# Blanking four slots' first rows ahead, and loading the fourth slot's rows before the padding fills

### What does this kernel compute?

```python
x = attention(q, k, v)                     # 1536 tokens x 512, window 96 plus 8 global keys
e_idx = np.argmax(x @ w_gate, axis=1)      # one of 8 experts for each token
for e in range(8):
    mask = e_idx == e
    h = np.maximum(x[mask] @ w1[e], 0.0)   # 512 -> 1024
    out[mask] = gate_w[mask, None] * eom[mask, e, None] * (h @ w2[e])
result = ((out @ w_a) * (out @ w_b)) @ w_out   # 512 -> 1536 -> 512
```

### What does the change do?

`EARLY_SLOTS` goes from 3 to 4, so ten blocks of 128 rows are zeroed before the scatter instead of six. They get one semaphore for each tile index, and GpSimd waits for tile t's before it goes on from tile t to the next, instead of for all of them after tile 0; the last three blocks are issued within tiles 0 and 1 of its scatter loop. The loads of the first weights move from steps 9, 10, 11 to 10 and 11. On SyncE the load of slot 3's rows goes ahead of all its fills, and the first store ahead of the fills of experts 0 to 3; the fill of expert 3 no longer goes ahead of the others.

```diff
-EARLY_SLOTS = 3
+EARLY_SLOTS = 4
...
-        s_blank = sem("first_rows_blank")
+        s_blank = [sem(f"rows_of_slot{i}_blank") for i in range(EARLY_SLOTS)]
...
             sp.wait_ge(s_tag, 1)
             load_slot(2, slot_x, s_sx)
             n = sp.value_load(table[0:1, 2 * SLOTS:2 * SLOTS + 1], min_val=E, max_val=MAX_SLOTS)
+            sp.wait_ge(s_tag, 3)
+            load_slot(3, slot_x, s_sx)
             sp.wait_ge(s_padi, 1)
-            pad_rows(sp, EARLY_SLOTS)
             sp.wait_ge(s_sx1, 16)
-            sp.wait_ge(s_sx, 32)
+            sp.wait_ge(s_sx, 48)
+            sp.wait_ge(s_yc, 1)
+            store_slot(0)
             for e in range(EARLY_SLOTS):
                 pad_rows(sp, e)
             for e in range(E):
                 sp.wait_ge(s_pads[e], 16)
-            sp.wait_ge(s_tag, 3)
-            load_slot(3, slot_x, s_sx)
-            sp.wait_ge(s_yc, 1)
-            store_slot(0)
...
-            early_rows = [e * REGION + i * P for e in range(EARLY_SLOTS) for i in range(EARLY_SLOTS - e)]
+            def blank(e, i):
+                row = e * REGION + i * P
+                pool.dma_start(x_sorted[row:row + P, :], zeros[:]).then_inc(s_blank[i], 16)
             pool.wait_ge(s_const, 6)
             for j in range(1, 12):
                 pool.wait_ge(s_qkdone, j)
-                if j in (1, 2, 3, 6, 7, 8):
-                    row = early_rows[(1, 2, 3, 6, 7, 8).index(j)]
-                    pool.dma_start(x_sorted[row:row + P, :], zeros[:]).then_inc(s_blank, 16)
-                for i in {9: (0,), 10: (1,), 11: (2, 3)}.get(j, ()):
+                for e, i in {1: ((0, 0),), 2: ((1, 0),), 3: ((2, 0),), 6: ((3, 0),), 7: ((0, 1),), 8: ((1, 1),),
+                             9: ((2, 1),)}.get(j, ()):
+                    blank(e, i)
+                for i in {10: (0, 1), 11: (2, 3)}.get(j, ()):
                     load_quarter(0, i)
...
                 place(t, t % 2)
-                if t == 0:
-                    pool.wait_ge(s_blank, 16 * EARLY_SLOTS * (EARLY_SLOTS + 1) // 2)
+                for e, i in {0: ((0, 2), (1, 2)), 1: ((0, 3),)}.get(t, ()):
+                    blank(e, i)
+                if t < EARLY_SLOTS:
+                    pool.wait_ge(s_blank[t], 16 * (EARLY_SLOTS - t))
```

### What did one profiled run look like?

How to read it: one execution, slowest core, us unless ns; L and a number is a source line. 1 busy time by engine, 2 the same in 40 slices (tenths; PEclk the granted TensorE clock), 3 DMA queues, 4 the chain that set the end, 5 groups by cost and what they waited for, 6 DMA issues and landing times.

```text
span 619.6 us, 10691 instructions
## 1 busy us (share of the span) xinstructions
PE 595.1 (96%) x3210; PEld 482.9 (78%) x3211; DVE 366.8 (59%) x852; ACT 290.5 (47%) x590; POOL 102.3 (17%) x203
## 2 busy tenths in 40 slices
PE   8989999987999999999899999999999999999995
PEld 6767666865888888888787888888888888888884
DVE  6778888884454644556515611188577777775320
ACT  3878878545455645656435422254323322331321
POOL 6334343620000010001300511000200000000102
PEclk9999999999999999999899999999999999999998
DMA  7999899567458557655940411201221112100011
GB/s 231 250 329 268 210 275 265 190 221 282 176 176 305 181 185 252 209 201 184 365 170 28 137 35 35 68 2 34 103 68 36 35 34 69 34 1 0 31 38 69
DMA packets 39175, 89.52 MB, mean 144 GB/s; under 512 B 3296, under 2 KB 14688, under 8 KB 38752
## 3 DMA queue, kind: packets, MB, share of 16 engines
q0 software_dynamic: 13552, 55.09, 25.5%
q1 hardware_dynamic: 25584, 33.94, 19.1%
HBM read 71.66 MB, written 17.36 MB: 144 GB/s over the span
## 4 chain that ended last, share of the span: by engine, by line
PE 75%; DVE 8%; DMA 6%; ACT 4%; issue 3%; SPq 1%; POOL 1%; ACTq 0%; POOLq 0%; DVEq 0%
PE wide L936 18%; PE wide L716 8%; PE wide L718 8%; PE wide L717 8%; PE bank L716 8%; PE bank L718 7%; PE bank L717 7%; DVE score L1352 3%; DMA k_sb<-k_in 2%; ACT prob L1031 2%; DMA x_sorted<-zeros 2%; PE wide L818 2%; DMA raw<-wab_in 2%; DMA slot_x<-x_sorted 1%; PE wide L755 1%
## 5 line engine op out<-in xcount | busy, mean ns | idle before, releaser
L936 PE MATMUL wide<-x_op,w_op 128*128 128x512 f32 x504 | 118.1, 389 | 0.0
L936 PEld LDWEIGHTS wide<-x_op,w_op 128*128 128x128 f32 x504 | 94.6, 188 | 19.6
L1437 DVE TENSOR_TENSOR wbuf<-raw,wbuf 128x2048 f32 (+1 forms) x36 | 80.9, 2288 | 35.4 <-ACT wbuf L1054 35.4
L1054 ACT ACTIVATE wbuf<-raw 128x2048 f32 (+1 forms) x36 | 67.0, 1907 | 18.0 <-issue 7.7
L1173 ACT ACTIVATE prod_s<-prod 128x512 fp32r<-128x512 f32 x24 | 15.3, 637 | 92.6 <-DVE prod L1637 74.0
L1031 ACT ACTIVATE prob<-score,negmax 128x256 f32<-128x256 f32 x96 | 47.8, 501 | 21.2 <-DVE negmax L1352 21.2
L716 PE MATMUL wide<-wbuf,slot_xT 128*128 (+1 forms) x128 | 52.2, 408 | 3.5 <-DVE slot_xT L1445 2.2
L716 PE MATMUL bank<-wbuf,slot_hT 128*128 (+1 forms) x128 | 52.6, 411 | 0.9 <-DVE slot_hT L1480 0.5
L1450 DVE TENSOR_TENSOR slot_hT<-wide,slot_hT 128x1024 fp32r<-128x1024 f32 x15 | 18.4, 1224 | 58.4 <-ACT slot_hT L1076 58.4
L718 PE MATMUL wide<-wbuf,slot_xT 128*128 (+1 forms) x128 | 50.6, 396 | 0.0
L718 PE MATMUL bank<-wbuf,slot_hT 128*128 (+1 forms) x128 | 50.6, 395 | 0.0
(11 more groups left out here) (230 smaller groups left out, 1263.7 us busy)
## 6 DMA issues: line engine op xcount, KB each, us to landing
raw<-w_in POOLq DMA_DIRECT2D x12, 2048.0 KB, 9.4
raw<-w_in POOLq DMA_DIRECT2D x16, 512.0 KB, 6.5
raw<-wab_in POOLq DMA_DIRECT2D x3, 2048.0 KB, 9.9
w_raw<-wab_in SPq DMA_DIRECT2D x12, 512.0 KB, 3.5
k_sb<-k_in SPq DMA_DIRECT2D x12, 448.0 KB, 6.4
slot_x<-x_sorted SPq DMA_DIRECT2D x17, 257.0 KB, 2.8
y_sorted<-slot_y SPq DMA_DIRECT2D x16, 257.0 KB, 6.2
y_sorted<-zeros SPq DMA_DIRECT2D x12, 257.0 KB, 5.2
```

The source lines that it names most:

```text
L936: last = nc.tensor.matmul(bank, w[left], t[right], start=fresh and not (k or left or right), stop=done and k == 1 and left == 1, skip_grou ...
L1054: nc.scalar.activation(dst, src if len(dst.shape) == 2 else src.unsqueeze(1), ACT.Copy).then_inc(s_hi[m], 1)
L1437: last = V.tensor_tensor(low[..., o:o + PART], src if len(hi.shape) == 2 else src.unsqueeze(1), hi, ALU.subtract)
```

### What were the times without the change?

| | |
|---|---|
| median of three runs | 618.72 us |
| profiled execution, its own time | 621.26 us |
| span of its profile | 619.6 us |
| mean granted TensorE clock | 0.992 |
| PE busy | 595.1 us (96%) |
| DVE busy | 366.8 us (59%) |
| ACT busy | 290.5 us (47%) |
| POOL busy | 102.3 us (17%) |

### What was predicted before the run?

TensorE, busy 96% of the span, was taken to bound the kernel. Removing slot 3's wait and slow restart, 3.6 + 1.45 = 5.05 us, less 0.5, gave 4.5 us: 618.7 to 614.2 us, range 611.5 to 617.8.

### Faster or slower?

The kernel now needs 1.4% more time.

The changed kernel takes 626.91 us, the median of four runs (625.68 to 628.67), against 618.06 us before, which now is the median of four runs too (616.41 to 620.65): a ratio of 1.0143, 95% interval 1.0116 to 1.0171, so 8.8 us or 1.4% slower. The profiled execution took 628.67 us, with a span of 626.9 us and a mean granted clock of 0.989.

What follows compares the result with a forecast made beforehand.

Steps and rivals of the forecast that it cites:

- at 0.5 us together: Stage one's four added zeroings of 257 KB and slot 4's load behind the fills: 0.5 us taken off the gain.
- the load would come in time: Slot 4's load behind the fills: DMA engines expected freer by then, so rows land before TensorE wants them near 161 us.
- 5.05 expected back from slot 3: Start of the slots: TensorE's 3.6 us wait for slot 3's load and 1.45 us of slow matmuls both go.
- The weight conversion beside it: ScalarE's conversion at 145.40 us, which waited 2.85 us for its load: 1 MB less of fills beside it, no later.
- The prediction's own case against itself: Late fills cost TensorE 4 us and a slow restart at slot 4, zeroings delay stage one's loads 2 us: about 620.5 us.
- the 1.45 that the prediction had read for slot 3: Eight matmuls after slot 3's wait, 152.48 to 155.77 us: 3.29 us instead of 1.84, so 1.45 more.

### Why was the prediction wrong?

It said 614.2 us, 4.5 less than before; the kernel took 626.91, 8.8 more. In what follows, stage one is the attention part, at whose end the tokens' rows have been scattered; slots 3 and 4 are the fourth and fifth of the blocks of 128 rows behind it; zeroings are the blocks that GpSimd blanks in stage one (six before, ten after), and fills are the zero rows that SyncE writes behind each expert's rows after the scatter.

**The main cause: the four added zeroings.** They had been put, with a possible delay of slot 4, at 0.5 us together. This is the term that was mis-sized most, and no row stood behind it. Ten zeroings with the old order of loads took 625.06 us against 617.81, so 7.25 us by themselves. The five profiles with ten zeroings have the end of stage one at 132.8 to 135.4 us, the three with six at 126.8 to 127.9. The profiles show how: a load of keys, issued at 28.8 to 30.0 us, takes 11.0 to 12.1 us in the three profiles with six zeroings, and 14.6 to 17.0 in the four that have three of the ten beside it. In the changed kernel it takes 15.39 us instead of 12.10 and is issued 1.0 us later, and TensorE's wait for it grows from 0.8 to 4.2 us. Behind the wait the same 52 matmuls take 6.97 us at a granted clock of 0.70, where they took 5.04 at 1.00: 1.9 us more.

That the load slows down by the bytes beside it is an estimate: three added zeroings of 257 KB are issued from 30.1 to 38.0 us, while the keys are on their way, and at the 372 GB/s that the kernel before moved from 29 to 38 us, with its DMA engines fully busy, their 0.77 MB take 2.1 us; with the fourth, issued at 23.64 us, it is 1.03 MB and 2.8 us. The load took 3.3 us longer. No run changes the bytes without the number of transfers, so the two are not told apart. Moving the shifted weight loads back changed nothing (627.32 us), and of GpSimd's waits in the changed kernel from 28 to 46 us none was ended by the landing of a zeroing, so neither the weights' timing nor the new semaphores are the cause. Issuing three of the zeroings earlier did not help (630.3 us). The prediction had a warning before it: the table of the 40 slices has the DMA at 0.7 to 0.9 in its first seven slices, and in the chain of waits of the kernel before stands a load of keys that takes 12.10 us and ends a wait of TensorE.

The Trainium skill, "DMA: Bandwidth & Descriptors", section "Issuing engines are not separate DMA queues", says that transfers started by different engines run on the same 16 DMA engines and interleave. By that rule GpSimd's zeroings and SyncE's keys share the engines, and the traces agree: the keys took 12.10 us with six zeroings and 15.39 with ten.

**The second cause: the fills now hold up slot 4.** With six zeroings and the new order of loads the kernel took 622.29 us, 4.5 more than before. The prediction worked out that slot 4's rows would land at about 165 us if the last fill took 9.62 us and the load 5.33 again, while TensorE would want them near 161, and then set this aside, because it expected the DMA engines to be freer by then. They were somewhat freer: the last fill took 8.43 us and the load 3.06, 3.5 us less together. But the fills went out later. All times here are on the clock of before, 6.2 us less than the trace of after. Slot 3's load took 6.99 us, not 5.33, and landed at 148.7 instead of 146.5; SyncE waits for it and stores slot 0 before it starts the fills. They went out at 149.9 to 153.3, where the prediction had 146 to 150, and between the last landing and slot 4's load SyncE spent another 1.5 us. So the load was issued at 163.2 and landed at 166.3, while TensorE wanted it at 160.8. The step that failed is that the load would come in time: 161 was right, and 165, without any help from freer engines, was 1.3 us too early.

TensorE's weight loads waited 5.6 us for it, by the same measure as the 3.6 us for slot 3. Then its granted clock was 0.51, the 1.2 GHz level, from 172.5 to 176 us: six matmuls took 2.50 us and four transposes 1.11, where at the 2.4 GHz level they take 1.38 and 0.44, so 1.8 more. That is 7.4 us for slot 4, against 5.05 expected back from slot 3, and the difference, 2.35, is what the stretch up to the fourth store grew by (59.59 against 57.24). With slot 4's load put ahead of the fills too, the changed kernel took 622.24 us instead of 626.91, and the wait was gone.

The Trainium skill, "TensorE: Matmul & The Clock Gate", section "What's actually happening", has the clock at 1.2 GHz after idling and at 2.4 GHz when busy. The trace agrees: 0.43 us a matmul after the wait, 0.23 later.

**The gain was real, but over-sized.** Slot 3's load did leave the fills behind, and its wait shrank from 3.6 to 0.6 us. The weight conversion beside it was no later, as forecast (143.7 us on the clock of before, against 145.4). The 5.05 us was worked out from a single profile of before, of an execution of 621.26 us against a median of 618.06. Another trace with the old order had a wait of 2.8 us instead of 3.6. Six zeroings, with the loads of slots 3 and 4 both ahead of the fills, gave 616.29 us against 618.10: 1.8 us (0.7 to 3.2), where the traces' own stretches showed 4.1. With ten zeroings the same two orders gave 622.24 and 625.06, 2.8 us apart.

The prediction's own case against itself had both causes, at sizes too small: 2 us for stage one's loads, where 7.25 was measured, and 4 us and a slow restart for slot 4, where the trace has 5.6 and 1.8. Its sum of 620.5 us also leaves only 0.85 us for that restart, beside the 1.45 that the prediction had read for slot 3; with 1.45 it is 621.1.

**What stays open.** The two parts alone cost 7.25 and 4.5 us, 11.7 together, and the whole change costs 8.8. The intervals are wide enough to take up most of that (6.3 to 9.1, 3.0 to 6.9, 7.2 to 10.6), but the price of the four zeroings depends on the order that they are measured with: 7.25 us with the old order, 4.6 with the new one (626.91 against 622.29), 5.95 with slot 4 ahead too (622.24 against 616.29). No run says whether the two costs really overlap. Nor is it explained why the kernel before spends 57.24 us in one profile on the stretch that takes 54.73 in another with the same order, or why issuing three zeroings earlier made TensorE's wait for keys 7.1 us instead of about 4.

### What carries over to other kernels?

A transfer that nothing waits for is not free where the DMA engines are 94% busy and a load already ends a wait of the bound engine: find the tightest load of that stretch, and charge it at least the added bytes at the rate of the stretch, and the slow restart after the wait. Here that estimate gave 2.1 to 2.8 us for a load that came 4.3 us later, with 1.9 us for the restart behind it, so it is a lower bound. A barrier (here the wait for all fills) that is moved behind one load stands before the next: work out when that one is needed and when the barrier ends, with what the issuing engine now waits for and issues before the barrier, and if the bound engine comes first by the durations at hand, count the wait. A quieter queue did come here, worth 3.5 us, and the later start of the fills took it back. A gain of a few microseconds read from one profile needs a look at that execution's own time beside the median: 3.2 us above it was as much as most of the gain.

### What did the runs show of the hardware?

Three added transfers of 257 KB beside a load of keys, and a fourth 6 us before it, made that load take 3.3 us longer (an estimate at 372 GB/s gives 2.1 us for the three and 2.8 for all four), and a further 1.9 us was lost by matmuls at the lower clock. With the three issued at 12 to 15 us instead of 30 to 38, the load of keys issued at 20.88 us took 16.78 us, where the same load took 8.3 us in the kernel before and 6.7 in the changed one, and TensorE waited 7.1 us for it. Behind the fourth store seven of the eight profiles agree within 0.7 us (432.7 to 433.4; that of before has 434.4), while stage one, where TensorE waits for DMAs, ends anywhere from 132.8 to 135.4 us in five kernels with the same ten zeroings.
